# Attention and two feed-forward layers on one core: more warm-up matmuls, a reordered first stage on TensorE and one weight load moved

## The edit

Four things. The queue requests weight block 7 (`w_in`, unit 5) ahead of the loop over units, and so ahead of the load of item 6. In `first_main` the loop over the two sides becomes the outer one, each of the 12 wide matmuls is directly followed by its narrow one, and every wide one starts its own columns. The warm-up in front of the first scores grows from 5 to 9 matmuls. The four transposes of the powers of the decay come before the scores of item 1, and two warm-up matmuls come between those scores and `first_main(0)`.

```diff
-            for j in range(3, len(W1_FIRST) + W_BUFS - 1):
+            for j in range(3, len(W1_FIRST) + W_BUFS):
                 load_weights(j)
-            next_w = [len(W1_FIRST) + W_BUFS - 1]
+            next_w = [len(W1_FIRST) + W_BUFS]
...
-                for a in range(KT):
-                    q, hh = divmod(a, 2)
-                    for i in range(2):
-                        nc.tensor.matmul(bank[side(i), a * ITEM:(a + 1) * ITEM], first_slot(n, a, i),
-                                         first_scores[n % 2][:, hh, 2 * q + i, :], start=a == 0, stop=False,
+                for side_ in range(2):
+                    for a in range(KT):
+                        q, hh = divmod(a, 2)
+                        cols = slice(a * ITEM, (a + 1) * ITEM)
+                        nc.tensor.matmul(bank[side(side_), cols], first_slot(n, a, side_),
+                                         first_scores[n % 2][:, hh, 2 * q + side_, :], start=True, stop=False,
                                          skip_group_check=True)
-                for a in range(KT):
-                    for i in range(2):
-                        m = nc.tensor.matmul(bank[i * PAD + 2 * GAP:(i + 1) * PAD, a * ITEM:(a + 1) * ITEM],
-                                             first_piece(n, a, i), first_scores[n % 2][:, 1, 2 + i, :], start=False, stop=True,
+                        m = nc.tensor.matmul(bank[side_ * PAD + 2 * GAP:(side_ + 1) * PAD, cols], first_piece(n, a, side_),
+                                             first_scores[n % 2][:, 1, 2 + side_, :], start=False, stop=True,
                                              skip_group_check=True)
...
-            keep_warm(5)
+            keep_warm(9)
             first_item_scores(0)
             first_keys(0)
-            first_item_scores(1)
             pe.wait_ge(k_wide_done, 1)
             for p in range(PAIRS):
                 m = nc.tensor.transpose(y_ps[:, 1, p * ITEM:(p + 1) * ITEM], k_wide[:, p, :], ident)
             m.then_inc(k_pow_ps, 1)
+            first_item_scores(1)
+            keep_warm(2)
             first_main(0)
```

## The computation

```python
for t in range(S):                      # B, H, S, D = 4, 8, 768, 48
    cur = einsum('bhd,bhe->bhde', u * k[t], v[t])
    y[t] = einsum('bhd,bhde->bhe', r[t], state + cur)
    state = w * state + einsum('bhd,bhe->bhde', k[t], v[t])
x = y as (3072, 384)
h = x @ w_in1;  x = (h * tanh(softplus(h))) @ w_out1
h = x @ w_in2;  out = where(h > 0, h, exp(h) - 1) @ w_out2
```

## Baseline

| | us |
|---|---|
| median of three runs | 875.01 |
| lowest, highest | 870.78, 877.13 |
| the profiled execution, its own time | 877.13 |
| its span in the trace | 875.3 |
| TensorE busy | 866.0 (99%) |
| VectorE busy | 527.7 (60%) |
| ScalarE busy | 386.5 (44%) |
| GpSimd busy | 182.7 (21%) |

### Its profile

The page is one execution under the profiler, slowest core; times in us unless marked ns, Lnnn a source line. Parts: engine busy times, 40 slices in busy tenths (PEclk is TensorE's granted clock), DMA queues, the critical chain, the costliest instruction groups (busy, mean ns, idle before and its releaser), DMA issues.

```text
span 875.3 us, 14250 instructions
## 1 busy us (share of the span) xinstructions
PE 866.0 (99%) x6270; PEld 715.4 (82%) x6270; DVE 527.7 (60%) x518; ACT 386.5 (44%) x414; POOL 182.7 (21%) x112
## 2 busy tenths in 40 slices
PE   8999999999999999999999999999999999999998
PEld 6877788888888888888878888888888888888886
DVE  5698986777776777643556654455455455455443
ACT  4687666656557656566878311211211211220211
POOL 2644443334533334300135400000000000000000
PEclk9999999999999999999999999999999999999999
DMA  5553331132112221202122310010110000100000
GB/s 198 175 194 116 116 124 62 54 112 99 53 62 88 67 102 59 98 1 82 55 73 80 137 36 1 37 37 0 37 37 1 36 1 1 37 0 1 37 1 36
DMA packets 19056, 55.57 MB, mean 63 GB/s; under 512 B 2864, under 2 KB 4912, under 8 KB 18992
## 3 DMA queue, kind: packets, MB, share of 16 engines
q1 hardware_dynamic: 13968, 43.69, 14.9%
q10 hardware_dynamic: 5024, 10.95, 3.5%
HBM read 43.23 MB, written 9.44 MB: 60 GB/s over the span
## 4 chain that ended last, share of the span: by engine, by line
PE 92%; ACT 3%; DVE 2%; POOL 1%; issue 1%; DMA 0%; ACTq 0%; POOLq 0%; DVEq 0%
PE y_ps L844 42%; PE h_ps L787 31%; PE a_ps L787 11%; PE a_ps L640 1%; PE h_ps L605 1%; PE a_ps L617 1%; PE a_ps L630 1%; ACT mid L1016 1%; PE y_ps L647 1%; DVE mid L1178 1%; PE y_ps L660 1%; ACT mid L1017 1%; ACT mid L961 0%; DMA w_raw<-in_w_in 0%; ACT L961 0%
## 5 line engine op out<-in xcount | busy, mean ns | idle before, releaser
L787 PE MATMUL h_ps<-x_split,win_hi 128*128 128x512 f32 (+1 forms) x864 | 265.8, 389 | 1.6 <-ACT mid L1017 1.6
L844 PE MATMUL y_ps<-g_hi,wout_hi 128*128 128x512 f32 x576 | 224.3, 389 | 1.8 <-DVE g_lo L1171 1.1
L844 PE MATMUL y_ps<-g_lo,wout_hi 128*128 128x512 f32 x576 | 224.1, 389 | 0.0
L844 PE MATMUL y_ps<-g_hi,wout_lo 128*128 128x512 f32 x576 | 224.1, 389 | 0.0
L787 PEld LDWEIGHTS h_ps<-x_split,win_hi 128*128 128x128 f32 x864 | 159.7, 188 | 35.2 <-issue 1.6
L787 PE MATMUL h_ps<-x_split,win_lo 128*128 128x512 f32 (+1 forms) x432 | 166.8, 386 | 0.0
L1178 DVE TENSOR_TENSOR mid<-mid 128x1024 f32<-128x1024 f32 x48 | 74.9, 1560 | 108.2 <-ACT mid L961 108.2
L1171 DVE TENSOR_TENSOR g_lo<-mid,g_hi 128x1024 fp32r<-128x1024 f32 x96 | 135.5, 1411 | 3.3
L844 PEld LDWEIGHTS y_ps<-g_hi,wout_hi 128*128 128x128 f32 x576 | 108.1, 188 | 25.2 <-DVE g_lo L1171 1.6
L844 PEld LDWEIGHTS y_ps<-g_hi,wout_lo 128*128 128x128 f32 x576 | 108.1, 188 | 22.5
L844 PEld LDWEIGHTS y_ps<-g_lo,wout_hi 128*128 128x128 f32 x576 | 108.1, 188 | 22.4
(11 more groups left out here) (137 smaller groups left out, 858.3 us busy)
## 6 DMA issues: line engine op xcount, KB each, us to landing
att<-in_att SPq DMA_DIRECT2D x20, 584.0 KB, 5.3
att<-in_att SPq DMA_DIRECT2D x20, 512.0 KB, 3.6
w_raw<-in_w_in SPq DMA_DIRECT2D x16, 384.0 KB, 3.3
w_raw<-in_w_out SPq DMA_DIRECT2D x16, 384.0 KB, 3.1
x_dram<-mid ACTq DMA_DIRECT2D x6, 768.0 KB, 3.3
att<-x_dram SPq DMA_DIRECT2D x6, 768.0 KB, 4.5
out<-mid ACTq DMA_DIRECT2D x5, 768.0 KB, 3.8
mid<-in_first_T SPq DMA_DIRECT2D x2, 512.0 KB, 4.1
```

The costliest lines, as they stand in the source:

```text
L787: m = nc.tensor.matmul(ps, a, b_, start=n == 0, stop=n == len(terms) - 1)
L844: m = nc.tensor.matmul(y_ps[:, o, :], a, b_, start=unit == 0 and t == 0 and j == 0, stop=unit == UNITS - 1 and t == 1 and j == 2, skip_gro ...
```

## Forecast, written ahead of the run

TensorE was taken to bound the kernel, busy for 866 of 875 us. 875.0 + 0.5 (start) - 0.5 (weights load) gave 875.0 us, leaning to 874.5 for a full clock reached earlier; range 871.0 to 878.0 us.

## On the chip

New time over old: 1.0131, so slower.

| us | before | after |
|---|---|---|
| median of four runs | 875.13 | 886.66 |
| lowest, highest | 870.78, 877.13 | 883.41, 887.02 |
| the profiled execution, its own time | 877.13 | 883.38 |
| its span in the trace | 875.3 | 881.5 |

The changed kernel takes 1.0131 times as long, with a 95% interval of 1.0086 to 1.0175: about 11.5 us more.

What follows compares the result with a forecast made beforehand.

Steps and rivals of the forecast that it cites:

- the reordered value matmuls are the same 24 and cost the same: Value products of the first four items: the new order keeps the same 24 matmuls at the same cost, so no change.
- The start: TensorE's work ahead of the first layer: added warm-ups cost 2.0 and about 0.6 us, partly returned; net 0 to +1.5.
- an earlier full clock: At the start, denser work may bring full speed earlier, returning about 0.9 + 0.9 us and about 0.5 us.
- The load: Weight block 7 comes perhaps 1 us earlier, item 6 leaves about 3 us later; net -0.5 us, between -1.5 and +1.
- up to 1 us: In the load's term: the product of the late item 6 holds up VectorE by at most this much.
- strongest case for a slower kernel: Clock rises no earlier and item 6 arrives late in one run: +2.6 us at the start, +1.5 behind it, 879 us.

## Looking back

### Why the prediction was wrong

It forecast 874.5 us, no change, and gave slower by over 1% a chance of 0.03; the kernel took 886.66 us, 1.3% more, outside the range of 871 to 878.

**The main cause, and the step that failed: "the reordered value matmuls are the same 24 and cost the same".** These are the matmuls of the value products of the first four items, in the one part of the change that reorders them. They are the same (twelve in each of four products, two instructions each), but a product went from 1.59 to 4.19 us. The new order changes the width of the weights at nearly every matmul, 64 columns, 32, 64, and stays on one half of the array's columns for six matmuls. Four products x 2.60 us are 10.4 of the 11.5 us; the 1.1 us left are within the spread of the runs. Put alone into the kernel before, the new order cost 10.2 us (884.60 against 874.41); with the old order put back into the changed kernel, the time was 873.83 against 874.41, ratio 0.9997 with an interval of 0.9971 to 1.0022.

**Two costs within it.** Under the old order, matmuls on the two sides start 7 ns apart and run together, 109 ns each. On one side at one width they take 218 ns each, and with a change of width at each, 349 ns. With all twelve matmuls made 64 columns wide, the third product took 2.38 us in the new order, and 1.55 us with the sides in turn as well, where the old order takes 1.59 us. The width is the costlier half, and it also takes away what alternating the sides would give: an order that changed side and width together still took 0.34 to 0.36 us a matmul. The Trainium skill, TensorEngine Tiling (Array Packing), section Key Properties, says that changing the tiling mode, not just the tile, drains TensorE, and that different tiles can work in parallel; the starts in the trace agree with both, with 202 ns from an instruction's start to the next across a change of width against 109 within one, and with the 7 ns between two sides; that the array is empty in between is not itself visible there. The timeline before gives the tile of each group (128*64 twelve times, then 128*32 twelve times), and I had used only the counts.

**The accumulation onto rows just written, which one might blame, costs nothing measurable.** At one width the step onto a place just written and the step to another both took 0.22 us. In the order that changed side and width together no matmul wrote where the one before it had, and the gaps stayed.

**The start: "net between 0 and +1.5 us, middle +0.5".** The forecast took six added warm-ups as 2.6 us and let an earlier full clock return most of it. Two traces that both reach full speed at about 15 us separate the two. With the changed kernel's start and the old order, nine warm-ups took 4.04 us where five had taken 2.48, and the first value product began at 19.05 us; with the new order alone in the kernel before, and so without added warm-ups, it began at 17.66 us. So the additions cost 1.4 us. In this pair the clock returned nothing for them: full speed came at 15 us with five warm-ups as with nine. And it came only at about 21 us in the trace of the kernel before, whose matmuls up to 17 us are the same as with the new order alone, so the program doesn't fix the moment. That denser work lets the engine reach full speed earlier is thus not shown. In the timed runs the 1.4 us don't stand out from the spread.

**The load: "-0.5 us, between -1.5 and +1".** The forecast had block 7 of the weights about 1 us earlier and item 6 about 3 us later. Both came true. Counted from the first matmul of the first layer, block 7 was requested at the same 14.5 us in both traces, ScalarE began on it 1.2 us earlier (its wait went from 1.67 to 0.44 us), and item 6 was requested 3.2 us later. What the late item then held up was sized too small. Before, item 6 was requested 2.8 us ahead of the block; after, right behind it:

```profile
47.84 0.33 SPq L315 DMA_DIRECT2D att<-in_att  x1
48.22 0.99 SPq L319 DMA_DIRECT2D att<-in_att  x1
50.64 0.33 SPq L332 DMA_DIRECT2D w_raw<-in_w_in  x1
```

That was the sync queue's timeline before, and this is after:

```profile
55.99 0.33 SPq L332 DMA_DIRECT2D w_raw<-in_w_in  x1
56.36 0.43 SPq L315 DMA_DIRECT2D att<-in_att  x1
56.83 0.43 SPq L319 DMA_DIRECT2D att<-in_att  x1
```

GpSimd then waited 8.84 us in place of 5.33, VectorE stood 4.31 us for GpSimd where I had given "up to 1 us", and TensorE 1.7 us. Against that, 1.2 and 1.1 us of TensorE's waits shrank to 0.5. Over the whole traces, TensorE's waits behind the start were 3.4 us before (1.6 + 1.1 + 0.7) and 3.1 us after (1.7 + 0.7 + 0.5 + 0.2). The new wait of 1.7 us had a companion that the waits don't count: shortly behind it the granted clock was 0.50 from 66 to 68 us, worth about 1.7 us by an estimate from the shares. Four other runs with the moved load had waits of 1.7 to 2.1 us there and no such stretch behind them; one, with a wait of 3.9 us, had it. From the first layer to the end, the trace with the moved load and the old order took 839.7 us and the one with the new order alone and the load unmoved 839.9 us, so the load is a wash within what the traces tell.

**The range.** It was built from the spread of the runs before and from two terms, each of one or two microseconds; the reordering had been given none at all. Its own strongest case for a slower kernel, 879 us, lay outside it. Without the reordering the forecast of 874.5 us would have come close to the 873.83 us measured, but partly by luck: it leaned on an earlier clock, which the added warm-ups are not shown to bring.

### What to carry to other kernels

When small matmuls are reordered, write down for each neighbour pair whether the tile's shape (here 128*64 or 128*32) changes and whether the half of the array does; a change of shape cost about 0.13 us more a matmul than its serial time here, and a kept half cost the whole overlap of two, 0.11 us a matmul. Put all matmuls of one tile shape together and alternate the halves within a shape. Such a loss is entered as busy time, so look at the spacing of the starts in the timeline and not at the waits.

### What the runs showed of the hardware that was not expected

- A change of the weights' width costs although TensorE waits for no other engine: 202 ns ahead of it and 160 or 133 ns behind it, where neighbours of one width take 109.
- Accumulating onto rows and columns written by the matmul just before cost nothing measurable (at one width, 0.22 us a matmul either way).
- When TensorE leaves half speed differs by execution: at about 21 us in the profiled run before, at about 6.7 us in that after, at about 15 us in those with the new order alone and with the old order put back, late in the nine warm-ups of the latter. The traces before and after begin with the same instructions, and one of them had its third group of warm-ups (three matmuls) done in 0.95 us, the other in 1.63. The share of granted clock shown for the first 20 us was 1.00 in both. The Trainium skill, TensorE: Matmul & The Clock Gate, section What's actually happening, says that the engine's default is 1.2 GHz and that activity releases 2.4 GHz, at a point that varies by 0.5 us either way; the 0.5 and 0.25 us of a warm-up matmul agree with the two levels, while the point varied by some 14 us between these two, and the measurement decides. Half speed for 14 us more costs some 7 us, an estimate, nearly as much as the whole spread of the kernel before (870.50 to 878.35 us). That fits the profiled execution of the changed kernel being at the low end of its runs; the runs without a trace can't be checked.
